# Turning attention probabilities as 64x64 tiles between the value products and the next scores

### What is the reference?

```python
def _attn_ref(q, k, v):
    scores = scale * np.matmul(q, k.transpose(0, 1, 3, 2))
    mask = (rel >= 0) & (rel < window)
    scores = np.where(mask, scores + bias[None], -1000000000.0)
    attn = np.exp(scores - np.max(scores, axis=-1, keepdims=True))
    attn = attn / (np.sum(attn, axis=-1, keepdims=True) + 1e-09)
    return np.matmul(attn, v)

def _moe_ref(x, w_in, w_out):
    h = x @ w_in
    return (h * np.clip(h + 3.0, 0.0, 6.0) / 6.0) @ w_out
...
    x = np.ascontiguousarray(attn_out.transpose(0, 2, 1, 3)).reshape(B * S, H * D)
    x = _moe_ref(x=x, **moe_kwargs)
    return _moe2_ref(x=x, **moe2_kwargs)
```

### What was edited?

From step 4 on, each block to turn is cut into four 64x64 tiles, each turned by an ordinary matmul against a 64x64 piece of the identity; each lands in the columns 128 to 511 of the two banks of the value products (`ps_out`), which were unused. `transposes(it - 1)` moves from behind the first two slots of iteration `it` to between `values(it - 2)` and `scores(it)`. ScalarE copies the turned blocks from there at its old place in its order, and copies the output of `values(it - 2)` only once `transposes(it - 1)` has ended. The order of VectorE's work stays.

```diff
@@ transposes
                 reach(pe, act_t, s)
+                a = prob[s % 2]
+
+                at = P if i else 0
                 if s >= EARLY:
-                    pe.wait_ge(dve_s, 4 * min(s + 2, STEPS))
+                    pe.wait_ge(dve_xl, s - 1)
+                    blocks = [(hh, hh, at) for hh in range(2)] + [(2 + hh, hh, 0) for hh in range(2) if i]
+                    behind = [(4 + hh, hh, P + at) for hh in range(2)]
+                    for n, hh, key in blocks + behind:
+                        for h in halves(g):
+                            own = slice(HP * h, HP * (h + 1))
+                            for c in range(2):
+                                last = pe.matmul(turned_beside(h, n, 1)[HP * c:HP * (c + 1)],
+                                                 a[own, hh, key + HP * c:key + HP * (c + 1)], ident[own, own],
+                                                 start=True, stop=True)
+                        if (n, hh, key) == blocks[-1]:
+                            last.then_inc(pe_t0, 1)
+                    last.then_inc(pe_t, 1)
+                    return
@@ turned_beside
+        def turned_beside(h, n, count):
+
+            return ps_o[:, h, P + HP * n:P + HP * (n + count)]
@@ scores on TensorE
                 reach(pe, dve_s, 4 * (s if s > EARLY else s - 1))
-                if s - 2 >= EARLY:
-                    pe.wait_ge(act_t, s - 1)
@@ values on TensorE
                 pe.wait_ge(act_t0, s + 1)
+                if s >= EARLY:
+                    pe.wait_ge(act_t, s + 1)
@@ TensorE's loop
                     values(it - OUT)
+                if FIRST < it <= STEPS:
+                    transposes(it - 1)
                 if it == 1:
...
-                if 0 <= it - 1 < STEPS and it != FIRST - 1:
+                if 0 <= it - 1 <= EARLY and it != FIRST - 1:
                     transposes(it - 1)
@@ take_pT on ScalarE
+                if s >= EARLY:
+                    act.wait_ge(dve_xl, s - 1)
+                    act.wait_ge(pe_t, s + 1)
...
+                    if s >= EARLY:
+                        for_h = len(halves(g))
+                        last = act.copy(pT[j][:, 0:n, 0:R].rearrange("p n (h r) -> p h n r", h=for_h),
+                                        ps_o[:, 0:for_h, P + 4 * j * HP:P + (4 * j + n) * HP].rearrange("p h (n r) -> p h n r", r=HP))
@@ take_x on ScalarE
+                if s + 1 < STEPS:
+                    act.wait_ge(pe_t, s + 2)
                 act.wait_ge(pe_o, s + 1)
```

More of the change, by code:

```diff
@@ L344, in turned_in @@
         def turned_in(s):
-            return ps_h if s < EARLY else ps_s
+            return ps_h
+        def turned_beside(h, n, count):
+            return ps_o[:, h, P + HP * n:P + HP * (n + count)]
         def valued_in(s):
@@ L774, in transposes @@
                 reach(pe, act_t, s)
-                if s >= EARLY:
-                    pe.wait_ge(dve_s, 4 * min(s + 2, STEPS))
-                first, second = turned_in(s)
                 a = prob[s % 2]
                 at = P if i else 0
+                if s >= EARLY:
[13 more added lines that the diff above has]
+                    return
+                first, second = turned_in(s)
                 for hh in range(2):
@@ L1150, in take_pT @@
                     n = 2 if j or i == 0 else 4
-                    if R == P:
+                    if s >= EARLY:
+                        for_h = len(halves(g))
+                        last = act.copy(pT[j][:, 0:n, 0:R].rearrange("p n (h r) -> p h n r", h=for_h),
+                                        ps_o[:, 0:for_h, P + 4 * j * HP:P + (4 * j + n) * HP].rearrange("p h (n r) -> p h n r", r=HP))
+                    elif R == P:
                         last = act.copy(pT[j][:, 0:n, :].rearrange("p n r -> p (n r)"), bank[:, 0:n * P])
```

### What does the profiler show before the change?

How to read it: one execution, slowest core, us unless ns; L and a number is a source line. 1 busy time by engine, 2 the same in 40 slices (tenths; PEclk the granted TensorE clock), 3 DMA queues, 4 the chain that set the end, 5 groups by cost and what they waited for, 6 DMA issues and landing times.

```text
span 836.5 us, 19127 instructions
## 1 busy us (share of the span) xinstructions
PE 818.6 (98%) x6809; PEld 696.1 (83%) x6809; DVE 478.7 (57%) x1469; ACT 398.7 (48%) x1057; POOL 243.6 (29%) x261
## 2 busy tenths in 40 slices
PE   7999999999999999999999998999999999999996
PEld 5888888888888888888888887777888888888885
DVE  8755575665766656756565576676554434555000
ACT  5675555545455445554554335544344343434342
POOL 5992000000000000000000102286666566666432
PEclk9999999999999999999999999999999999999999
DMA  8764211102112111121100025475455544442100
GB/s 245 216 199 152 77 52 58 33 15 76 52 42 67 33 40 51 53 75 36 35 10 2 27 88 140 146 257 165 137 165 163 175 150 141 150 147 91 44 20 11
DMA packets 54429, 80.21 MB, mean 96 GB/s; under 512 B 11752, under 2 KB 28136, under 8 KB 54210
## 3 DMA queue, kind: packets, MB, share of 16 engines
q1 hardware_dynamic: 47986, 67.57, 26.6%
q0 software_dynamic: 4000, 11.29, 4.1%
q10 hardware_dynamic: 2352, 0.14, 0.3%
HBM read 69.51 MB, written 11.30 MB: 97 GB/s over the span
## 4 chain that ended last, share of the span: by engine, by line
PE 90%; DMA 3%; DVE 3%; issue 1%; POOL 1%; ACT 1%; POOLq 0%; SPq 0%; DVEq 0%; ACTq 0%
PE ps_h L860 24%; PE ps_y L877 22%; PE ps_h L1018 16%; PE ps_s L1048 15%; PE ps_out L805 4%; PE ps_s L763 3%; PE ps_y L1043 2%; DMA en_all<-y_scratch,gather_ids 1%; DMA y_scratch<-gate_tok 1%; PE ps_s L782 1%; PE ps_s L788 1%; DVE arena L1408 1%; PE ps_s L785 1%; PE ps_out L969 1%; PE ps_out L1048 0%
## 5 line engine op out<-in xcount | busy, mean ns | idle before, releaser
L860 PE MATMUL ps_h<-x_hi,win_hi 128*128 128x256 f32 x576 | 165.6, 295 | 0.1
L860 PE MATMUL ps_h<-x_lo,win_hi 128*128 128x256 f32 x576 | 158.5, 283 | 0.0
L860 PE MATMUL ps_h<-x_hi,win_lo 128*128 128x256 f32 x576 | 158.3, 283 | 0.0
L1179 ACT CAST gated_hi<-gated 128x256 fp32r<-128x256 f32 x144 | 58.7, 407 | 137.0 <-PE ps_y L877 94.8
L1452 DVE TENSOR_TENSOR gated_lo<-gated,gated_hi 128x256 fp32r<-128x256 f32 x144 | 65.4, 454 | 100.6 <-ACT gated_hi L1179 100.6
L860 PEld LDWEIGHTS ps_h<-x_hi,win_hi 128*128 128x128 f32 x576 | 107.8, 190 | 8.4 <-issue 2.7
L877 PE MATMUL ps_y<-wout_hi,gated_hi 128*128 128x512 f32 x288 | 114.3, 397 | 0.0
L877 PE MATMUL ps_y<-wout_hi,gated_lo 128*128 128x512 f32 x288 | 114.0, 396 | 0.0
L636 POOL MEMSET arena<- 128x64 bf16 x2 | 0.2, 152 | 390.1 <-DVE x_lo L1426 390.1
L877 PE MATMUL ps_y<-wout_lo,gated_hi 128*128 128x512 f32 x288 | 112.4, 390 | 0.0
L860 PEld LDWEIGHTS ps_h<-x_hi,win_lo 128*128 128x128 f32 x576 | 107.9, 191 | 2.3
(11 more groups left out here) (246 smaller groups left out, 1535.4 us busy)
## 6 DMA issues: line engine op xcount, KB each, us to landing
arena<-in_moe_w SPq DMA_DIRECT2D x64, 512.0 KB, 4.7
arena<-in_v SPq DMA_DIRECT2D x40, 128.0 KB, 3.2
y_scratch<-y_sb SPq DMA_DIRECT2D x9, 512.0 KB, 4.1
en_all<-in_moe_w_in SPq DMA_DIRECT2D x16, 256.0 KB, 3.8
arena<-in_v SPq DMA_DIRECT2D x16, 256.0 KB, 3.2
en_all<-in_moe_w_out SPq DMA_DIRECT2D x16, 256.0 KB, 3.5
arena<-in_q SPq DMA_DIRECT2D x31, 128.0 KB, 2.5
arena<-in_k SPq DMA_DIRECT2D x31, 128.0 KB, 3.0
```

Of the source, the lines that this page charges most:

```text
L860: last = pe.matmul(ps_h[m % 2][:, 0:TB], a[:, c, w], r[:, c, x], start=n == 0, stop=n == 3 * KC - 1)
L1179: act.copy(gh[m % 2][:], gate[:]).then_inc(act_gh, 1)
```

### How fast was the old version?

| what | value |
|---|---|
| time, median of 3 runs | 834.78 us (834.6 to 836.44) |
| profiled execution: time, span | 838.33 us, 836.5 us |
| granted TensorE clock, mean | 0.997 of full |
| PE busy in the span | 818.6 us (98%) |
| DVE busy, ACT busy | 478.7 us (57%), 398.7 us (48%) |
| PE busy from 100 to 400 us | 300.00 of 300.00 us |
| PE share of the chain that ended last | 90% |

### What was predicted before the run?

TensorE, busy without a gap from 100 to 400 us, was taken to set the time. Turning +3 us and waits +3 us made +6 us, discounted to +4 us: 838.5 us, 80% range 830 to 845 us.

### What happened to the run time?

The kernel needs nearly the same time, 0.36% more.

The changed kernel takes 838.80 us (median of 5 runs, 837.93 to 839.52), the kernel before 834.78 us (834.6 to 836.67, 5 runs). The ratio is 1.0036 with a 95% interval of 1.0019 to 1.0053: slower by about 0.4%.

A forecast was written before the change was run, and what follows sets the result against it.

The forecast's parts named there:

- 3 us for dearer turning: Turning on TensorE: 0.15 us more in some 22 steps, 0.1 us in 6, less about 1 us: +3 us.
- 3 us for waits: TensorE, turning right behind the values, waits for VectorE's normalised probabilities: some 12 waits of 0.25 us, +3 us.
- took 2 us off: The sum for turning and waiting, +6 us, was discounted to +4 us.
- the iteration that the forecast had read: An iteration with three slots: normalising ends at 224.56 us, values at 224.53 us; TensorE would wait 0.2 to 0.6 us.
- the pace of the value products: Value products of the same shape take 17 ns an instruction, so 48 turning instructions take 0.8 us, 0.15 us more.
- The forecast's reason for its discount: Turning: tiles in four quadrants may overlap better than the short value products show; +6 us became +4 us.
- The steps of 64 rows: Turning in 8 steps: no tile shape change amid the slots, 24 instructions in 0.4 to 0.6 us, about -1 us.
- The forecast's strongest other side: Turning shares start-up and drain with neighbouring 64x64 tiles, 13 ns an instruction, 0.15 us gained per step: 829 us; faster 0.27.

### Why was the prediction right, and where its sum was not?

The forecast was 838.5 us, slower, and 838.8 us was measured against 834.8 us. The direction was right and so was the larger of the two reasons. That the number fits to 0.3 us is luck in part: the forecast had 3 us for dearer turning and 3 us for waits, 6 us in all, and took 2 us off. Over the changed part of the trace 0.8 and 3.5 us were measured. (4 us on the time before would also be 838.8 us, not the 838.5 us that was written down.)

**The main cause.** TensorE had no gap in this part of the kernel, and the change made it wait for VectorE. The turning was moved ahead of two slots, to a point where the normalised probabilities are just being finished. Since it now also stands ahead of the scores and slots of its own iteration, VectorE, which follows them, ends its normalising later relative to the start of the next values: by 0.43 us in the iteration that the forecast had read, by about 0.7 us in most. Seven of 35 iterations waited or started late, 3.5 us of the 4.3 us by which the changed part grew. With the normalising put before the second slot in the six iterations that precede a wait, and the turning of the first iteration put back at its old place, the growth fell from 4.33 to 1.00 us in the trace with no wait left. The time went from 0.36% (0.19 to 0.53) to 0.11% (-0.07 to 0.28) over the kernel before; these intervals overlap, so the traces carry the proof.

**The wait: right in kind and nearly in total, by a different split.** The forecast had about 12 waits of 0.25 us, 3 us, one behind most iterations with three slots. For the iteration that it had read it said 0.2 to 0.6 us, and 0.52 us was measured. There were six waits of 0.07 to 0.70 us, 2.28 us in all, behind 17 iterations with three slots. Three slots alone don't make a wait: VectorE must end with the values or behind them. Five of the six had VectorE ending 0.87 to 1.00 us behind the start of the values, and in the sixth, as in three of these five, the values were the short ones of query rows without keys before them, over after 0.40 us and not 0.90. The iteration that the forecast had read was of this kind. In the 11 iterations without a wait VectorE ended at least 0.38 us before the values did. The number of router products that VectorE had done meanwhile doesn't tell them apart: one iteration waited behind none, and several with four each had no wait. The seventh, 1.23 us in the first iteration of the new order, wasn't foreseen, though the trace before shows the normalising there 1.72 us behind the start of the values. Its form in the early steps took 1.8 us where the later one takes 1.3 us. After the change two subtractions of the gate ahead of it took 1.0 us each instead of 0.6; why is open.

**The cost of turning: the term that was wrong in size.** The forecast took the pace of the value products, 24 instructions in 0.40 us or 17 ns each, for the pace of the turning, and got 0.8 us for 48 instructions where six transposes had cost 0.65 us. Measured were 0.70 us, 14.6 ns each: full steps lost 0.04 us and not 0.15. The short run of value products, which follows 128x128 matmuls, holds a start that a run behind other small tiles doesn't have. By the single starts in the trace they come in rounds of four, one on each tile: the second round begins 0.107 us behind the first, each later one 0.058 us behind the round before, so six rounds take 0.40 us and twelve behind other small tiles 0.70 us. The forecast's reason for its discount, that tiles in four quadrants may overlap better than the short value products show, came out in effect, 0.1 us in each of 22 steps, though the rounds are as fast in both and only the start differs. The steps of 64 rows were to gain about 1 us in all, with 24 instructions in 0.4 to 0.6 us. They took 0.69 us and gained 0.2 us in all: the kernel turns 64 rows on two of the four tiles, again in twelve rounds of 0.058 us, now of two instructions. That a round costs the same with half the tiles fits this; no run separates it from other causes. In sum +0.8 us and not +3 us.

**The change of tile shape.** Going from 128x128 matmuls to 64x64 tiles and back cost 0.36 us: with the turning by tiles put back amid the slots it took 1.06 us, between other small tiles 0.70 us. The Trainium skill, page TensorEngine Tiling (Array Packing), section Key Properties, says that changing the tiling mode drains TensorE, while different tiles can work in parallel. The 0.36 us fit the first, and the second fits that the instructions start 14.6 ns apart while a record of one lasts 218 ns. The same page of the Trainium skill, section Restrictions, says that column tiling disables the transpose mode for float32. That is consistent with the ordinary matmuls of the change, two instructions each, and no run here tried the other form.

**The way to a gain that didn't come true.** The forecast's strongest other side was 829 us: tiles at 13 ns an instruction that share start and drain with their neighbours, 0.15 us gained in each step. At 13 ns 48 instructions take 0.62 us, which is 0.03 us under the 0.65 us of the transposes; the other 0.12 us stood on the sharing alone. The sharing is real, since the same tiles cost 0.36 us less there than amid the slots. But the kernel before had no change of shape to pay for full blocks, so there was nothing to win back: its transposes are 128x128, like the slots around them. With the turning left at its old place but in tiles, the kernel took 846.9 us; moved as whole blocks, 845.8 us; the kernel before took 834.6 us on that chip. The change avoids a cost that only half of it would have brought.

**The order of VectorE's work.** To normalise earlier everywhere is no free repair. It took away the waits and held up the gate of the second slot: in the first iteration the values then waited 1.45 us through ScalarE's copy, and the slots lost 0.9 us, so that 1.25 us were left of the 2.3 us and the time stayed 0.39% over the kernel before. In the kernel before the same edit alone cost 1.3 us of the trace, all in the first iteration.

### What carries over to other kernels?

When work moves earlier on the bounding engine, compare for each repetition when its input is ready with when it will be wanted, not for one repetition only: here 28 of 35 iterations had slack and seven paid 3.5 of the 4.3 us. The trace before has both times for every repetition. Small tiles are cheap next to other small tiles and cost a change of shape next to large ones; take the price of an instruction from a long run of it, and check that all tiles are filled. When profiled executions differ from the medians by as much as the effect, compare a stretch that ends with the changed part.

### What did the runs show of the hardware that wasn't expected?

- Going from 128x128 matmuls to 64x64 tiles and back costs TensorE 0.36 us (1.06 against 0.70 us); six 128x128 transposes amid 64x64 tiles cost a piece 0.3 us more than at their old place (3.21 us against 2.24 + 0.66).
- Float32 matmuls on 64x64 tiles run at 14.6 ns an instruction with all four tiles in turn and at 29 ns with two (0.70 us for 48, 0.69 us for 24), so a turning of 64 rows costs as much as one of 128.
- A run of such matmuls that follows 128x128 ones, or a wait, has a start of its own: the second round over the four tiles begins 0.107 us behind the first, later ones 0.058 us apart.
- A transpose of 128x128 float32 costs 0.11 us amid other 128x128 matmuls (0.66 us for six); the same block as four tiles amid other 64x64 tiles 0.117 us (0.70 us for six).
